# A dense layer of one fused kernel: two x buffers split a block ahead, outputs that run two slices behind across blocks, gate logits as split products

## Chip, cores and metric

The kernel runs on one core of one Trainium2 chip. The metric is the device time of one execution in microseconds (us); lower is better.

## What is computed

The program is three layers in a row on 4608 rows (8 sequences of 576) of width 512. The change touches the second layer, and the gate logits of the third, which are computed inside the loops of the second.

```
attn_out = linear attention with feature maps          # (4608, 512), called x below
h   = x @ w_in                                         # 512 -> 2048
g   = h * cos(h)
x2  = g @ w_out                                        # 2048 -> 512
logits = x2 @ w_gate + modality_bias[modality_id]      # 8 experts
e_idx  = argmax(logits);  gate = softmax(logits)[e_idx]
out[rows of e] = gate * (relu(x2 @ w1[e]) @ w2[e])     # per expert
```

## The kernel before

Products of matrices run on TensorE (PE) with operands split in two: a value v becomes hi (v rounded to the type float32r) and lo = v - hi, and three products hi*hi, hi*lo, lo*hi stand for one float32 product. The weights of the dense layer (`win_s`, `wout_s`) were split during the attention.

**The dense layer** goes through nine blocks of 512 rows, and each block through FT = 16 slices of 128 hidden features. For slice f of block i:

- `hidden(i, f)` on PE (line 719): 12 products into one of three PSUM banks `ps_h`.
- ScalarE (ACT) line 810 scales h to turns with rounding; VectorE (DVE) lines 945, 950, 953, 958 reduce the angle; ACT line 818 takes the sine (the cosine of h); DVE line 964 multiplies, giving g.
- ACT line 800 (`g_high`) rounds g to `g_hi`, DVE line 935 (`g_low`) subtracts to `g_lo`.
- `outputs(i, f)` on PE (line 733): 12 products, accumulated over the 16 slices in the four banks `ps_y`.

PE issues `hidden(f)`, then `outputs(f - 2)`. At the end of a block it issues `outputs(14)`, then `hidden(i + 1, 0)`, then `outputs(15)`. ACT issues, per slice: `g_high` of the slice before, the turns, the sine, a rounding copy for the expert weights. DVE issues: `g_low` of the slice before, the four angle steps, the product g.

**Beside this**, in each of the first eight blocks, one expert's weights are loaded (line 622, 16 pieces of 256 KB into `e_raw`), split by ACT (line 824) and GpSimd (POOL, line 678, `e_split`), and stored to DRAM (line 608). SyncE (SP) issues all these transfers in order. A piece of the next block's x (line 633) comes into one buffer `x_raw`; at slice 15 it is split: ACT rounds two halves to `x_hi` (line 783), POOL (line 647) and DVE (line 920) subtract for `x_lo`. There is one `x_hi` and one `x_lo`.

**The gate logits** of the block before are made in slices 2 to 11: `ps_y` is copied to `x2` at slice 0 by ACT (793, 794) and DVE (930, 931); PE transposes a column group (`x2_transpose`, line 693) at slices 2, 4, 6, 8; ACT copies it to `x2T` (line 776); PE multiplies by the gate weights in float32 (`logit_product`, line 698) at slices 3, 5, 7, 9; DVE adds (845, 848). At slice 11 DVE chooses the expert (`choose`, from line 870), at 12 it counts (`count`, line 886).

The order on every engine is the order of these Python loops; engines meet by semaphores. Blocks 1 to 7 are one hardware loop.

Of the kernel before, what the change touches and what calls it, by code (L numbers as in the profile page):

```python
# [7 lines left out]
def attention_then_two_moe_layers(  # L8
# [29 lines left out]
    P = 128  # L38
# [37 lines left out]
    with ctx:  # L76
# [425 lines left out]
        with ExitStack() as a:  # L502
# [16 lines left out]
            x2 = sb("x2", [P, BT, DM])  # L519
            x2T = sb("x2T", [P, DM])  # L520
            logitsT = sb("logitsT", [P, BLK])

            x2_flat = x2[:, :, :].rearrange("p j d -> p (j d)")
# [8 lines left out]
            numbers_i = x2_flat[:, free:free + N_ALL].bitcast(I32)  # L532
            biased = sb("biased", [P, BT, NE])
            top4 = sb("top4", [P, BT])
            e_raw = [sb(f"e_raw{i}", [P, 512]) for i in range(2)]
# [8 lines left out]
            xlo_dve = sem("xlo_dve")  # L544
            h_done = sem("h_done")
# [19 lines left out]
            x2T_copied = sem("x2T_copied")  # L565
# [8 lines left out]
            SET_UP_STEPS = 7  # L574
            XP = 2
            ROUTE_STEPS = 5 + BT
# [10 lines left out]
            def blocks(eng, body):  # L587

                body(0, True, True)
                with eng.Fori(1, NBLK - 1) as i:  # L590
                    body(i, True, False)
                body(NBLK - 1, False, False)

            with nc.Block() as block:

                @block.sync
                def _(sp):
# [12 lines left out]
                    def store_x2(i):  # L610

                        sp.wait_ge(x2_act, i + 1)
                        sp.wait_ge(x2_dve, i + 1)
                        sp.dma_start(x2_blocks[i, :, :, :], x2[:, :, :]).then_inc(x2_stored, 16)

                    def body(i, split, first):
                        for f in range(PIECES):
                            if split:

                                wait(sp, elo_done, PIECES * i + f - 1)  # L620
                                src = w1_v[i, f // 2, f % 2, :, :] if f < W1P else w2_v[i, f - W1P, :, :]
                                sp.dma_start(e_raw[f % 2][:, :], src).then_inc(raw_in[f % 2], 16)
                            if f >= 2 and split:
                                store(i, f - 2)
                            elif f < 2 and not first:
                                store(i - 1, PIECES - 2 + f)
                            if f == 2 and not first:
                                store_x2(i - 1)
                            if f == PIECES // 2 and split:

                                sp.wait_ge(xlo_pool, i + 1)
                                sp.wait_ge(xlo_dve, i + 1)
                                sp.dma_start(x_raw, x_blocks[:, :, bass.ds((i + 1) * BLK, BLK)]).then_inc(x_in, 16)

# [9 lines left out]
                def _(pool):  # L644
                    def split_rows(i):
                        pool.wait_ge(xhi_done, 2 * i + 1)
                        nc.gpsimd.tensor_tensor(x_lo[:, 0:XP, :], x_raw[:, 0:XP, :], x_hi[:, 0:XP, :].bitcast(F32),  # L647
                                                ALU.subtract).then_inc(xlo_pool, 1)

                    split_rows(0)  # L650

                    for s in range(2):
                        pool.wait_ge(xo_stored[s], 16 * (PAIRS // 2))
# [13 lines left out]
                    iota(numbers_i[:, N_ORG:N_ALL], [[P, RT]], -int(SKIP), 1)  # L667
                    pool.wait_ge(numbers_made, 5)
# [3 lines left out]
                    with pool.Fori(0, NE) as e:  # L672
                        for f in range(PIECES):
                            if f == PIECES - 1:
                                split_rows(e + 1)

                            pool.wait_ge(ehi_done, PIECES * e + f + 1)
                            nc.gpsimd.tensor_tensor(e_split[f % 2][:, 1, :], e_raw[f % 2][:, :],  # L678
                                                    e_split[f % 2][:, 0, :].bitcast(F32),
                                                    ALU.subtract).then_inc(elo_done, 1)  # L680

                @block.tensor
                def _(pe):
                    def x2_transpose(i, c, bank=ps_t, once_added=True):

                        if c == 0:
                            pe.wait_ge(x2_act, i)
                            pe.wait_ge(x2_dve, i)
# [7 lines left out]
                    def logit_product(i, c, rows=x2T, bank=ps_t, alone=True):  # L696
                        pe.wait_ge(x2T_copied, KD * i + c + 1)
                        nc.tensor.matmul(bank[0:NE, :], gate_w[:, c, :], rows[:, :],
                                         start=(alone or c == 0), stop=(alone or c == KD - 1)).then_inc(logit_done, 1)
# [8 lines left out]
                    def hidden(i, f):  # L708

                        wait(pe, g_done, FT * i + (-3 if f == 0 else 0 if f < 3 else f - 1 if f == FT - 1 else f - 2))  # L710
                        for c in range(KD):

                            if f == 0 and c == 0:
                                pe.wait_ge(xlo_pool, i + 1)
# [744 lines left out]
```

## Time and profile before

| what | us |
|---|---|
| median of 3 runs (lowest to highest) | 1858.65 (1857.53 to 1860.46) |
| the profiled execution: device time | 1856.88 |
| its span, first to last instruction | 1855.2 |
| PE busy in the span | 1769.2 (95%) |
| DVE, ACT, POOL busy | 1138.8, 757.9, 393.4 |
| granted TensorE clock in the dense layer's blocks 1 to 8 | 1.00 of full speed |

The attention fills the first 434 us, the dense layer runs from there to about 1306 us, routing and the experts take the rest. In the rows below a line begins with the time from the span's start and the duration, both in us; a bracket at the end is the time that the engine sat idle before it and what ended that.

### The profile page before, as it was taken

What the parts mean: (1) busy time and instruction counts of PE and PEld (TensorE: products, weight loads), DVE (VectorE), ACT (ScalarE), POOL (GpSimd) and SP (SyncE); (2) the same over time, 40 slices, a digit from 0 to 9 for tenths busy, and PEclk for the clock granted to TensorE, in tenths of its full rate; (3) what the DMA queues carried; (4) which work ended last, traced back from release to release, by engine and by line L of the source; (5) the groups of instructions that cost most, each with busy time, mean ns of one, the idle gap of its engine ahead of it and who ended that gap; (6) DMA issues with size and microseconds to landing.
All of it is one profiled execution on the core that took longest, in us unless ns stands there. A gap on an engine that the chain in (4) does not pass through costs nothing. (4 is left out here: it accounts for less than half of the span.)

```text
span 1855.2 us, 30417 instructions
## 1 busy us (share of the span) xinstructions
PE 1769.2 (95%) x9360; PEld 1423.2 (77%) x9361; DVE 1138.8 (61%) x1792; ACT 757.9 (41%) x1689; POOL 393.4 (21%) x516
## 2 busy tenths in 40 slices
PE   8999999996999999999999999999589999999997
PEld 7888888885777777777777777778378888888885
DVE  6888888885776777777777777766622222222222
ACT  6677777763444444444444444433111111111111
POOL 2222222222222222222222222200211121122121
PEclk9999999998999999999999999999889999999999
DMA  4444434432444443434353535300564115111510
GB/s 152 157 130 142 153 124 150 145 105 81 165 152 156 157 159 142 158 141 161 124 191 119 181 124 185 122 35 1 204 257 184 45 45 216 40 45 40 216 46 28
DMA packets 75924, 239.96 MB, mean 129 GB/s; under 512 B 9390, under 2 KB 9518, under 8 KB 70768
## 3 DMA queue, kind: packets, MB, share of 16 engines
q1 hardware_dynamic: 66928, 209.87, 32.5%
q0 software_dynamic: 8960, 29.63, 4.5%
q8 instruction: 20, 0.33, 0.1%
q14 instruction: 16, 0.13, 0.0%
HBM read 144.04 MB, written 96.21 MB: 129 GB/s over the span
## 5 line engine op out<-in xcount | busy, mean ns | idle before, releaser
L719 PE MATMUL ps_h<-x_hi,w_in_split 128*128 128x512 f32 x1152 | 390.2, 400 | 15.8 <-POOL x_lo L647 11.3
L733 PE MATMUL ps_y<-w_out_split,g_hi 128*128 128x512 f32 x1152 | 357.3, 391 | 11.7 <-DVE g_lo L935 11.7
L719 PEld LDWEIGHTS ps_h<-x_hi,w_in_split 128*128 128x128 f32 x1152 | 217.5, 189 | 93.6 <-issue 27.8
L678 POOL TENSOR_TENSOR e_split<-e_raw,e_split 128x512 fp32r<-128x512 f32 x128 | 165.5, 1293 | 579.0 <-ACT e_split L824 579.0
L733 PEld LDWEIGHTS ps_y<-w_out_split,g_hi 128*128 128x128 f32 x1152 | 214.7, 188 | 63.9 <-DVE g_lo L935 19.8
L818 ACT ACTIVATE angle<-angle,half_pi 128x512 f32<-128x512 f32 x144 | 104.3, 724 | 375.2 <-DVE angle L958 375.2
L719 PE MATMUL ps_h<-x_lo,w_in_split 128*128 128x512 f32 x576 | 225.8, 392 | 0.0
L733 PE MATMUL ps_y<-w_out_split,g_lo 128*128 128x512 f32 x576 | 224.5, 390 | 0.0
L1240 PE MATMUL ps_out<-w_sb,t_hi 128*128 x624 | 199.4, 400 | 1.8 <-DVE t_lo L1407 1.8
L1227 PE MATMUL ps_hid<-w_sb,r_hi 128*128 x624 | 175.8, 404 | 2.6 <-DVE r_lo L1387 1.7
L935 DVE TENSOR_TENSOR g_lo<-g,g_hi 128x512 fp32r<-128x512 f32 x144 | 130.8, 908 | 74.4 <-ACT g_hi L800 70.1
L964 DVE TENSOR_TENSOR g<-ps_h,angle 128x512 f32<-128x512 f32 x144 | 99.5, 691 | 104.9 <-ACT angle L818 104.9
L338 PE MATMUL ps_kv<-vv,kp 128*128 128x128 f32 x1280 | 154.0, 276 | 0.0
L482 DVE RECIPROCAL rden<-rden 128x288 f32<-128x288 f32 x64 | 125.0, 1953 | 42.1 <-ACT rden L423 42.1
L338 PEld LDWEIGHTS ps_kv<-vv,kp 128*128 128x128 f32 x1280 | 148.7, 193 | 0.0
L1227 PEld LDWEIGHTS ps_hid<-w_sb,r_hi 128*128 128x128 f32 x624 | 115.2, 190 | 28.6 <-issue 3.3
L1240 PEld LDWEIGHTS ps_out<-w_sb,t_hi 128*128 128x128 f32 x624 | 114.2, 188 | 26.9 <-issue 2.0
L1402 DVE TENSOR_SCALAR place<-ps_out,gates 128x512 f32<-128x512 f32 x39 | 29.3, 751 | 171.4 <-PE ps_out L1240 171.4
L1395 DVE TENSOR_SCALAR place<-ps_hid 128x512 f32<-128x512 f32 x39 | 27.0, 692 | 169.6 <-PE ps_hid L1227 169.6
L409 ACT ACTIVATE kp<-ps_k,place 128x128 f32<-128x128 f32 x288 | 109.3, 379 | 49.6 <-DVE place L455 24.7
L733 PEld LDWEIGHTS ps_y<-w_out_split,g_lo 128*128 128x128 f32 x576 | 108.1, 188 | 22.8
L1280 ACT ACTIVATE t_hi<-ps_t 128x512 fp32r<-128x512 f32 x78 | 42.4, 595 | 202.1 <-PE ps_t L1251 202.1
(167 smaller groups left out, 2928.3 us busy)
## 6 DMA issues: line engine op xcount, KB each, us to landing
expert_weights_split<-e_split SPq DMA_DIRECT2D x128, 512.0 KB, 3.8
w_sb<-expert_weights_split SPq DMA_DIRECT2D x40, 1024.0 KB, 6.2
e_raw<-in_moe_w SPq DMA_DIRECT2D x128, 256.0 KB, 3.0
vv<-in_v_pad SPq DMA_DIRECT2D x32, 640.0 KB, 3.8
place<-in_qk_t SPq DMA_DIRECT2D x16, 576.0 KB, 5.9
qk<-in_qk_t SPq DMA_DIRECT2D x16, 576.0 KB, 6.0
x_transposed<-room POOLq DMA_DIRECT2D x32, 288.0 KB, 5.6
place<-x_transposed SPq DMA_DIRECT2D x9, 1024.0 KB, 7.5
```

The costliest lines, as they stand in the source:

```text
L338: ins = nc.tensor.matmul(ps_kv[:, at:at + P], kp[mpar][:, (SPLIT - 1) * h + x, s, :], vv[mpar][:, SPLIT * h + x, :], start=(x == 0), stop= ...
L409: nc.scalar.activation(kp[p][:, at, 0, :], src, ACT.Exp, bias=k_neg[p][:, at:at + 1])
L482: nc.vector.reciprocal(rden[c][:, :], rden[c][:, :]).then_inc(rden_done, 1)
L678: nc.gpsimd.tensor_tensor(e_split[f % 2][:, 1, :], e_raw[f % 2][:, :], e_split[f % 2][:, 0, :].bitcast(F32), ALU.subtract).then_inc(elo_do ...
L719: ins = nc.tensor.matmul(ps_h[bank(f)][:, :], w, x[:, c, :], start=(c == 0 and w is hi and x is x_hi), stop=(c == KD - 1 and w is lo))
L733: ins = nc.tensor.matmul(ps_y[j][:, :], x, wout_s[:, f, s, :], start=(f == 0 and n == 0), stop=(f == FT - 1 and n == 2))
L818: nc.scalar.activation(angle[f % 2][:, :], angle[f % 2][:, :], ACT.Sin, bias=half_pi[:, 0:1], scale=-1.0).then_inc(cos_done, 1)
L935: nc.vector.tensor_tensor(g_lo[f % 3][:, :], g[f % 2][:, :], g_hi[f % 3][:, :].bitcast(F32), ALU.subtract).then_inc(glo_done, 1)
L964: nc.vector.tensor_tensor(g[b][:, :], ps_h[bank(f)][:, :], angle[b][:, :], ALU.mult).then_inc(g_done, 1)
L1227: ins = nc.tensor.matmul(ps_hid[h][:, :], x[:, c, :], w(2 * c + h, s), start=(c == 0 and n == 0), stop=(c == KD - 1 and n == 2))
L1240: ins = nc.tensor.matmul(ps_out[:, :], x[:, c, :], w_down(W1P + c, s), start=(c == 0 and n == 0), stop=(c == KF - 1 and n == 2))
L1280: nc.scalar.activation(t_hi[:, 4 * b:4 * b + 4, :].rearrange("p c r -> p (c r)"), ps_t2[b][:, :], ACT.Copy).then_inc(thi_done, 1)
```

## The change

Six things are done together. x_hi and x_lo get two buffers each; the next block's x is loaded at slice 2 straight into the other `x_lo` and split in four pieces at slices 4, 6, 8, 10, each by one ACT copy and one POOL subtraction in place. PE issues `outputs(i - 1, 14)` and `outputs(i - 1, 15)` behind `hidden(i, 0)` and `hidden(i, 1)` of the next block; the copies of `ps_y` move to slice 1. The logits become two float32r products of split rows (`xt_hi`, `xt_lo`) with gate weights padded to 128 columns (hi in 0 to 7, lo in 8 to 15, zeros behind), which adds a DVE subtraction for each column group (line 879 of the new file) and one addition in `choose`. The steps move: transposes at slices 3, 5, 7, 9, products at 4, 6, 8, 10; the ACT copy of the transposed rows stands ahead of the weight copy, and the DVE addition of logits ahead of g. To make room, g is written over the angle, `g_hi` and `g_lo` have two buffers, `x2` lies in the old x buffer, and the expert pieces are loaded into the low half of `e_split`, so that a load waits for the store of the piece two before. The first block's x is split in four pieces by DVE and POOL in turn. The hardware loop holds two blocks.

```diff
-            x_hi = sb("x_hi", [P, KD, BLK], F32R)
-            x_lo = sb("x_lo", [P, KD, BLK], F32R)
+            x_hi = [sb(f"x_hi{i}", [P, KD, BLK], F32R) for i in range(2)]
+            x_lo = [sb(f"x_lo{i}", [P, KD, BLK], F32R) for i in range(2)]
-            g = [sb(f"g{i}", [P, BLK]) for i in range(2)]
-            g_hi = [sb(f"g_hi{i}", [P, BLK], F32R) for i in range(3)]
-            g_lo = [sb(f"g_lo{i}", [P, BLK], F32R) for i in range(3)]
+            g = angle
+            g_hi = [sb(f"g_hi{i}", [P, BLK], F32R) for i in range(2)]
+            g_lo = [sb(f"g_lo{i}", [P, BLK], F32R) for i in range(2)]
...
-            TRANSPOSE_AT = [2 + 2 * c for c in range(KD)]
-            PRODUCT_AT = [3 + 2 * c for c in range(KD)]
-            TURN_AT = 2 * KD + 2
+            SPLIT_AT = [4 + 2 * c for c in range(KD)]
+            TRANSPOSE_AT = [3 + 2 * c for c in range(KD)]
+            PRODUCT_AT = [4 + 2 * c for c in range(KD)]
+            TURN_AT = 3 + 2 * KD
...
-                                wait(sp, elo_done, PIECES * i + f - 1)
+                                wait(sp, e_stored[f % 2], 16 * (PIECES // 2 * i + f // 2))
-                                sp.dma_start(e_raw[f % 2][:, :], src).then_inc(raw_in[f % 2], 16)
-                            if f >= 2 and split:
-                                store(i, f - 2)
+                                sp.dma_start(e_split[f % 2][:, 1, :].bitcast(F32), src).then_inc(raw_in[f % 2], 16)
+                            if f and split:
+                                store(i, f - 1)
...
                         for f in range(PIECES):
-                            if f == PIECES - 1:
-                                split_rows(e + 1)
+                            if f in SPLIT_AT:
+                                split_rows(e + 1, 1 - b, SPLIT_AT.index(f))
...
-                        nc.tensor.matmul(bank[0:NE, :], gate_w[:, c, :], rows[:, :],
+                        for n, x in enumerate(rows):
+                            ins = nc.tensor.matmul(bank[:, :], gate_s[:, c, :], x[:, :],
...
-                        outputs(i, FT - 2)
-                        if split:
-                            hidden(i + 1, 0)
-                        outputs(i, FT - 1)
+                            if f >= 2:
+                                outputs(i, f - 2)
+                            elif not first:
+                                outputs(i - 1, FT - 2 + f)
...
+                    def x2T_low(i, c, rows=(xt_hi, xt_lo), bank=ps_t):
+                        dve.wait_ge(xt_hi_done, KD * i + c + 1)
+                        nc.vector.tensor_tensor(rows[1][:, :], bank[:, :], rows[0][:, :].bitcast(F32),
+                                                ALU.subtract).then_inc(xt_lo_done, 1)
```

On ACT, in the loop over blocks, the slice with the transposed rows (`x2T` before, `xt_hi` now) and the start of the next one stood so before (slice 2 into 3):

```order
L818 ACTIVATE angle0<-angle0,half_pi 128x512
L821 ISA
L824 ACTIVATE e_split0<-e_raw0 128x512
L775 REGISTER_ALU
L776 ACTIVATE x2T<-ps_t 128x512
L800 ACTIVATE g_hi2<-g0 128x512
L807 REGISTER_ALU
L810 ACTIVATE turns1<-ps_h0 128x512
L818 ACTIVATE angle1<-angle1,half_pi 128x512
```

and stands so now (slice 3 into 4):

```order
L852 ACTIVATE angle1<-angle1,half_pi 128x512
L807 REGISTER_ALU
L808 ACTIVATE xt_hi<-ps_t 128x512
L858 ACTIVATE e_split1<-e_split1 128x512
L830 ACTIVATE g_hi1<-angle1 128x512
L839 REGISTER_ALU
L844 ACTIVATE turns0<-ps_h1 128x512
L811 ISA
L812 ACTIVATE x_hi0<-x_lo0 128x512
L852 ACTIVATE angle0<-angle0,half_pi 128x512
```

The copy of the transposed rows moved from behind the weight copy (`e_split`) to ahead of it, and a quarter of the x split came in between the turns and the sine of the next slice.

On POOL, the end of the loop over blocks, slices 14 and 15, before:

```order
L678 TENSOR_TENSOR e_split0<-e_raw0,e_split0 128x512
L646 ISA
L647 TENSOR_TENSOR x_lo<-place,x_hi 128x1024
L677 REGISTER_ALU
L678 TENSOR_TENSOR e_split1<-e_raw1,e_split1 128x512
```

and slices 3 to 6 of a block now:

```order
L702 TENSOR_TENSOR e_split1<-e_split1 128x512
L659 ISA
L660 TENSOR_TENSOR x_lo0<-x_lo0,x_hi0 128x512
L701 REGISTER_ALU
L702 TENSOR_TENSOR e_split0<-e_split0 128x512
L701 REGISTER_ALU
L702 TENSOR_TENSOR e_split1<-e_split1 128x512
L659 REGISTER_ALU
L660 TENSOR_TENSOR x_lo0<-x_lo0,x_hi0 128x512
```

One subtraction of 1024 columns once a block became four of 512 columns, in every second slice from 4 to 10; DVE has none of them after the first block.

## Rows read from the trace of the kernel before

**Rows 1.** The windows view, one block, slice 0 to slice 0: busy us (x instructions).

```profile
632.05:728.77 96.72, 95.23 (x414) 73.81 (x413) 70.39 (x114) 43.08 (x74) 23.11 (x17) 1.00 0.44 152
```

**Rows 2.** Line 931, the last copy of a block's outputs: its view by source.

```profile
L931 DVE COPY x<-ps_y x9: 679/681/682, 535.3 to 1304.5; 128x512 f32<-128x512 f32 x9
```

**Rows 3.** The timeline of PE around a transposition and a logit product.

```profile
639.22 0.60 PE L693 MATMUL ps_t<-ident,x 128*128 128x128 f32 x4
...
639.89 0.40 PE L719 MATMUL ps_h<-x_lo,w_in_split 128*128 128x512 f32 x1
...
644.90 0.39 PE L733 MATMUL ps_y<-w_out_split,g_lo 128*128 128x512 f32 x1
645.22 1.03 PE L698 MATMUL ps_t<-x2T,gate_w 128*8 128x512 f32 x2
646.17 0.50 PE L719 MATMUL ps_h<-x_hi,w_in_split 128*128 128x512 f32 x1
646.51 0.39 PE L719 MATMUL ps_h<-x_lo,w_in_split 128*128 128x512 f32 x1
```

**Rows 4.** The waits view of PE: total us, times, longest.

```profile
PE ps_y L733 <- DVE g_lo L935: 11.7, 19, 1.6
PE ps_h L719 <- POOL x_lo L647: 11.3, 1, 11.3
```

**Rows 5.** The timeline of DVE, ACT and POOL through one plain slice.

```profile
615.53 0.41 DVE L945 TENSOR_SCALAR turns<-turns 128x512 f32<-128x512 f32 x1
...
618.52 0.62 ACT L824 ACTIVATE e_split<-e_raw 128x512 fp32r<-128x512 f32 x1
...
619.21 1.29 POOL L678 TENSOR_TENSOR e_split<-e_raw,e_split 128x512 fp32r<-128x512 f32 x1 [4.15 <-ACT e_split L824]
...
619.92 0.58 ACT L810 ACTIVATE turns<-ps_h 128x512 f32<-128x512 f32 x1
...
620.04 1.01 DVE L935 TENSOR_TENSOR g_lo<-g,g_hi 128x512 fp32r<-128x512 f32 x1 [0.70 <-ACT g_hi L800]
...
620.98 0.41 DVE L945 TENSOR_SCALAR turns<-turns 128x512 f32<-128x512 f32 x1
```

**Rows 6.** The timeline of DVE from slice 11 to 13, choice and count between.

```profile
693.41 0.43 DVE L945 TENSOR_SCALAR turns<-turns 128x512 f32<-128x512 f32 x1 [0.38 <-ACT turns L810]
...
706.79 0.42 DVE L945 TENSOR_SCALAR turns<-turns 128x512 f32<-128x512 f32 x1
```

**Rows 7.** The timeline of ACT: the copy of the transposed rows, and what follows.

```profile
644.48 0.58 ACT L776 ACTIVATE x2T<-ps_t 128x512 f32<-128x512 f32 x1
644.96 0.62 ACT L800 ACTIVATE g_hi<-g 128x512 fp32r<-128x512 f32 x1
```

**Rows 8.** The timeline of POOL and DVE at the split of x, slice 15.

```profile
621.52 2.40 POOL L647 TENSOR_TENSOR x_lo<-place,x_hi 128x1024 fp32r<-128x1024 f32 x1 [1.01 <-ACT x_hi L783]
...
622.15 2.32 DVE L953 SCALAR_TENSOR_TENSOR angle<-turns,angle 128x512 f32<-128x512 f32 x1
```

**Rows 9.** The timeline of DVE and POOL in the routing, behind the dense layer.

```profile
1332.05 0.41 DVE L1346 TENSOR_TENSOR of_tile<-slot_f,room 128x258 f32<-128x258 f32 x1
...
1332.60 0.62 POOL L1144 TENSOR_TENSOR at_tile<-of_tile,room 128x258 f32<-128x258 f32 x1 [1.29 <-DVEq L1348]
1332.61 0.89 DVE L1349 TENSOR_TENSOR at_tile<-of_tile,room 128x258 f32<-128x258 f32 x1
...
1333.17 0.80 POOL L1144 TENSOR_TENSOR at_tile<-of_tile,gate 128x258 f32<-128x258 f32 x1
```

**Rows 10.** The timeline of POOL and DVE at one conversion in block 0.

```profile
466.07 1.30 POOL L678 TENSOR_TENSOR e_split<-e_raw,e_split 128x512 fp32r<-128x512 f32 x1 [4.15 <-ACT e_split L824]
...
466.93 0.48 DVE L906 CAST x<-x 128x36 f32<-128x36 int32 x1
```

**Rows 11.** The DMA view: issues, KB each, median us to landing.

```profile
expert_weights_split<-e_split SPq DMA_DIRECT2D x128, 512.0 KB, 3.8
...
e_raw<-in_moe_w SPq DMA_DIRECT2D x128, 256.0 KB, 3.0
```

More of the change, by code:

```diff
@@ L531, in attention_then_two_moe_layers @@
             free += RT * NE
-            numbers_i = x2_flat[:, free:free + N_ALL].bitcast(I32)
+            numbers_i = turns[1][:, 0:N_ALL].bitcast(I32)
             biased = sb("biased", [P, BT, NE])
             top4 = sb("top4", [P, BT])
-            e_raw = [sb(f"e_raw{i}", [P, 512]) for i in range(2)]
             e_split = [sb(f"e_split{i}", [P, 2, 512], F32R) for i in range(2)]
@@ L819, in body @@
                                                  scale=-1.0).then_inc(cos_done, 1)
+                            if not first and f in TRANSPOSE_AT:
+                                copy_x2T(i, TRANSPOSE_AT.index(f))
                             if split:
                                 act.wait_ge(raw_in[f % 2], 16 * (PIECES // 2 * i + f // 2 + 1))
-                                wait(act, e_stored[f % 2], 16 * (PIECES // 2 * i + f // 2))
-                                nc.scalar.activation(e_split[f % 2][:, 0, :], e_raw[f % 2][:, :], ACT.Copy).then_inc(ehi_done, 1)
-                            if not first and f in TRANSPOSE_AT:
-                                copy_x2T(i, TRANSPOSE_AT.index(f))
-                        g_high(i, FT - 1)
-                    act.sem_inc(x2T_copied, KD)
-                    split_rows(0)
+                                nc.scalar.activation(e_split[f % 2][:, 0, :], e_split[f % 2][:, 1, :].bitcast(F32),
+                                                     ACT.Copy).then_inc(ehi_done, 1)
+                        if not split:
+                            g_high(i, FT - 1)
+                    act.sem_inc(xt_hi_done, KD)
+                    act.wait_ge(x_in, 16)
+                    for c in range(KD):
+                        split_first(c)
                     blocks(act, body)
@@ L902, in make_constants @@
                         then(nc.vector.memset(cum[:, 0:BT, :], 0.0))
-                        then(nc.vector.memset(logitsT[:, :], 0.0))
                         dve.wait_ge(small_in, 32)
@@ L927, in copy_x2, with body @@
                         dve.wait_ge(x2_stored, 16 * (i + 1))
-                        dve.wait_ge(numbers_done, 2)
-                        nc.vector.tensor_copy(x2[:, 2, :], ps_y[2][:, :])
-                        nc.vector.tensor_copy(x2[:, 3, :], ps_y[3][:, :]).then_inc(x2_dve, 1)
+                        for j in (2, 3):
+                            nc.vector.tensor_copy(x2[:, j, :], ps_y[j][:, :]).then_inc(x2_dve, 1)
                     def g_low(i, f):
                         dve.wait_ge(ghi_done, FT * i + f + 1)
-                        nc.vector.tensor_tensor(g_lo[f % 3][:, :], g[f % 2][:, :], g_hi[f % 3][:, :].bitcast(F32),
+                        nc.vector.tensor_tensor(g_lo[f % 2][:, :], g[f % 2][:, :], g_hi[f % 2][:, :].bitcast(F32),
                                                 ALU.subtract).then_inc(glo_done, 1)
-                    def body(i, split, first):
+                    def body(i, half, split, first):
                         for f in range(FT):
@@ L943, in body @@
                                 g_low(i, f - 1)
+                            elif not first:
+                                g_low(i - 1, FT - 1)
                             dve.wait_ge(scaled, t + 1)
```

234 lines of the change are left out of this document (137 added, 97 removed).

## The prediction

> **What bounds the kernel now.** I read the page first (PE is busy in 95% of the span), then the windows view by blocks, the waits view of PE, and the timelines of single slices. A block of the dense layer lasts 96.7 us, and PE is busy in 95.2 of them [rows 1]; the reader should see that DVE, at 70.4, is far from full there. The copies of line 931 give the frame: nine of them, from 535.3 to 1304.5 [rows 2].
>
> PE's 96.7 us can be taken apart. From the second product behind a transposition (639.89) to the last of the slice (644.90) there are 22 products, so one takes 0.228 [rows 3]; 384 of them take 87.5. Four transposed tiles cost 639.89 - 639.22 - 0.23 = 0.44 in PE's stream, five times a block: 2.2. A float32 logit product costs 646.51 - 644.90 - 2 x 0.228 = 1.15, four times: 4.6. That makes 94.3, and 2.4 are left for waits. The waits view names them: `outputs` waits for `g_lo` 19 times, 11.7 us [rows 4]; these and the waits for x_lo lie at the end of a block, where `outputs(14)`, the new block's `hidden` and `outputs(15)` follow each other without a slice of distance.
>
> **The second chain.** A busy share does not show that ACT, DVE and POOL form a chain nearly as slow as PE. In a plain slice DVE's line 945 starts at 615.53 and again at 620.98: 5.45 us [rows 5], against 24 x 0.228 = 5.47 on PE. It runs: sine, weight copy on ACT (to 619.14), POOL's subtraction (to 620.50), `g_lo`, the four angle steps, the next sine. POOL is in it because `g_lo`, with two inputs in SBUF, ends at 621.05, 0.55 after POOL, however early it was issued [rows 5]. The same is seen at the split of x: line 953 took 2.32 and ended 0.55 after POOL's 2.40 [rows 8]. DVE operations that read PSUM show no such wait. Choice and count together make two slices last 706.79 - 693.41 = 13.38 instead of 10.90 [rows 6].
>
> **The change, part by part.**
>
> PE. The four logit products become eight products of ordinary size: 8 x 0.228 = 1.8 instead of 4.6, 2.8 less a block. Outputs two slices behind, and x split early, take away the 2.4 of waits. PE alone would need 87.5 + 2.2 + 1.8 = 91.5, which is 5.2 less a block. If a padded product of split rows still took 1.15, PE would need 94.3, which the next paragraph covers.
>
> The chain. Every quarter of x on POOL meets a slice behind a transposition. In slices 3, 5, 7, 9 ACT's copy of the transposed rows now stands ahead of the weight copy; it takes 0.48 of ACT's time from start to start [rows 7], and POOL, `g_lo` and all behind them come that much later: +0.48. Before, it stood behind the weight copy, where it was covered by POOL's work. The extra DVE subtraction reads PSUM and falls into the time in which `g_lo` waits for POOL: 0, and at most 0.7 if that cover went.
>
> In slices 4, 6, 8, 10 ACT rounds a quarter of x between turns and sine, where it waits for DVE anyway: 0. POOL then subtracts 512 columns, 1.29 as its weight piece [rows 5]. When? Counted from the start of the weight copy: POOL is free again at +1.98 (620.50 against 618.52), `g_lo` holds DVE until +2.53, and line 945 follows. ACT goes on at some 0.5 per instruction (weight copy, `g_hi`, turns, then 0.62 for the quarter), so POOL's input is there at about +2.2. POOL is thus waiting while `g_lo` runs, and line 945 is issued behind it. Who goes first? In the routing both engines stand in the same position with parts exchanged: DVE's line 1349 is issued at 1332.61 while POOL runs, POOL's next operation starts at 1333.17, DVE ends at 1333.50, 0.28 after POOL's first one, and POOL's second takes 0.80 instead of 0.62 [rows 9]. The engine that waited went ahead of the next operation of the engine that had run. So POOL should go before line 945. Is line 945, with one input, held up? The nearest row is the conversion of 36 values, one input in SBUF: it took 0.48 and ended at 467.41, just behind POOL's 467.37 [rows 10]. It waited. So I take that line 945 waits: an operation that has waited ends sooner than alone by some 0.14 (line 1349: 0.28 against 0.41 of line 1346 of the same size), so POOL ends 1.15 behind `g_lo`, line 945 0.28 later, against 0.34 now: +1.1, less the 0.07 by which line 945 starts ahead of the recorded end of `g_lo` [rows 5]: +1.0. The bounds are 0 (line 945 goes first or isn't held, and line 953 finds POOL nearly done) and 1.3 (a full piece).
>
> The rule of the Trainium skill, in "SBUF — State Buffer", section "Who interferes with whom", speaks against this change: a tensor_scalar between SBUF tiles can take both read ports, and then it contends with GpSimd like an operation with two inputs, the first to issue holding them for the whole instruction. By that rule line 945 is held, which is the 95.9 below; no row here shows a tensor_scalar of 512 columns beside POOL, and without the rule the chain would need 91.8.
>
> Sum of the chain in a block from 1 to 7: five plain slices 27.25; slice 1 with the copies of `ps_y`, 5.65 (two of 0.68 [rows 2], 0 to 1.4 more than a plain one, 0.2 taken since `g_lo` waits for POOL there too); choice and count 13.38 (the added operation falls into their wait for POOL); four pairs of 2 x 5.45 + 0.48 + 1.0 = 12.4, 49.6. Together 95.9. That is above PE's 91.5: **the chain becomes the bound**, and the block goes from 96.7 to 95.9, 0.8 less.
>
> Seven periods between the copies of blocks 0 and 7: -6. The start: PE waited 11.3 for POOL's first half of x_lo [rows 4]; now a DVE piece of 0.7 behind half an ACT piece stands there instead of 2.40 [rows 8]: -2. Block 0 has quarters but no transposed rows, and POOL comes after line 945 there, so only line 953 is late: 4 x 0.3 = +1. The last block has no weight pieces and so no POOL in the chain; it has PE's 2.8 and 2.4 to gain and must work off PE's lag behind the chain, up to 4: -1. The tail's four products lose 0.7 each and get a subtraction of 0.7 each: 0. Moved transfers: x is loaded 13 slices earlier and needed at slice 4, behind cover; the rest of SP's queue is in the rival below. **Sum: -8, so 1849 us** against the profiled 1856.9. The median of the runs, 1858.65, lies 1.8 above that execution, so a median may come out 1 or 2 higher; the range has room for it. About 0.2%, 3.7 us, is what a measurement of this kernel can tell from no change.
>
> **Rivals.**
>
> *POOL's quarters cost nothing.* Line 945 goes first, or isn't held with one input. Then a pair costs 11.4 to 11.8 (up to 0.4 for line 953), the chain 91.8 to 93.5, and PE 91.5. The block takes about 93, 3.7 less; with seven periods, -26, and the ends, -2: about 1829. For it: no row shows line 945 beside POOL, and `g_lo` and 945 follow without a gap. Against: rows 9 and 10.
>
> *Slower: the expert pieces wait for their stores.* A piece is now loaded into the buffer from which the piece two before is stored. One round: weight copy and POOL 2.0 [rows 5], two issues about 0.4, store 3.8, load 3.0 [rows 11], together 9.2, against 10.9 for two plain slices. It decides when the two transfers together take over 1.7 longer, as beside the 1 MB loads and stores of x and x2, which now both start at slices 2 to 4. If landings grow to 9.5 together, a round takes 11.9 and adds 1.0 to each of three pairs of plain slices: +3 a block, 2.2 more than now, +15 in seven and -2 at the ends: about 1870. Half of that growth, +1.5 a block, gives 1860. Against it: the medians leave room, and stretched slices leave more.
>
> *No difference.* A pair costs the full 1.3 and the lag is carried into the last block: 96.7 a block, ends 0: 1857.
>
> **How the numbers follow.** The forecast (1841 to 1854) has 0.50, the cheap quarters 0.27, no difference 0.11, the slow transfers 0.12. The range from 1826 to 1859 takes in the first three and leaves out the slow rival and the fringes. Faster by over 0.2%: 0.40 of the forecast's 0.50 and all 0.27, 0.67. Within 0.2%: 0.10 and 0.08 of the third case, 0.18. Slower: 0.12 and 0.03, 0.15.
>
> **What would show it.** In the new profile: eight products instead of four long ones; no wait of `outputs` at a block's end; PE waiting in slices 4 to 10 instead, in `logit_product` or `outputs`, for DVE. Line 945 in slices 4, 6, 8, 10 lasting 1.2 to 1.5 and ending just behind POOL's quarter, and the copies of `ps_y` 95.9 apart. Line 945 at 0.42 everywhere and copies 93 apart would prove the first rival; ACT's weight copy waiting for a DMA, the second. A period under 91.5 would refute the whole division of PE's time.

## The result, and the profile after

The changed kernel takes 1847.63 us (median of 5 runs, 1845.83 to 1851.65), the kernel before 1857.53 beside it (5 runs, 1855.8 to 1860.46): a ratio of 0.9948 with a 95% interval of 0.9931 to 0.9965, so about 10 us less. The forecast was 1849. The profiled execution of the changed kernel is its longest, 1851.65 (span 1849.9); there the attention took 2.3 longer (ACT's first x_hi at 433.2 instead of 430.9), so the two traces are compared from that point on. From the first x_hi to the start of the last copy of `ps_y` the dense layer takes 864.0 us instead of 873.6.

The windows view by blocks of the changed kernel (from slice 0 to slice 0 on DVE, blocks 0 to 8; the columns are from, to, length, then the busy time of PE, PEld, DVE, ACT and POOL, the granted clock, DMA share and GB/s) answers to [rows 1]:

```profile
440.03:530.13 90.10, 86.74 (x377) 69.44 (x376) 65.02 (x102) 41.18 (x69) 26.52 (x20) 1.00 0.39 143
530.13:625.16 95.03, 92.65 (x410) 75.95 (x409) 73.92 (x118) 43.38 (x74) 26.00 (x20) 0.98 0.43 155
625.16:722.16 97.00, 95.18 (x422) 78.15 (x421) 73.55 (x119) 43.49 (x74) 26.00 (x20) 0.98 0.43 158
722.16:818.20 96.04, 91.77 (x408) 74.05 (x407) 75.66 (x118) 42.36 (x74) 26.52 (x20) 1.00 0.41 148
818.20:916.12 97.92, 94.32 (x419) 76.10 (x418) 75.29 (x119) 42.37 (x74) 26.50 (x20) 1.00 0.43 156
916.12:1012.13 96.01, 91.65 (x406) 73.99 (x407) 75.63 (x119) 42.36 (x74) 26.52 (x20) 1.00 0.41 148
1012.13:1108.26 96.13, 92.94 (x414) 75.22 (x413) 75.63 (x119) 42.37 (x74) 26.51 (x20) 1.00 0.43 153
1108.26:1203.42 95.16, 91.76 (x410) 74.42 (x409) 75.75 (x118) 42.38 (x74) 26.51 (x20) 1.00 0.42 152
1203.42:1288.18 84.76, 83.78 (x379) 69.05 (x378) 61.43 (x113) 31.78 (x51) 0.00 (x0) 1.00 0.05 19
```

Blocks 3, 5 and 6 last 96, as the forecast had it, though PE needs far less; blocks 2 and 4 are 1 to 2 longer, blocks 1 and 7 are shorter by 1, and blocks 1 and 2 show a granted clock under 1. The same windows of the kernel before, for blocks 0, 1 and 8:

```profile
440.57:531.69 91.12, 85.94 (x371) 68.66 (x370) 66.43 (x105) 41.11 (x67) 23.10 (x17) 1.00 0.42 142
531.69:628.44 96.75, 95.23 (x413) 73.79 (x413) 70.38 (x113) 43.07 (x72) 23.09 (x17) 1.00 0.44 152
1208.79:1295.51 86.72, 86.72 (x380) 67.94 (x380) 58.98 (x106) 31.79 (x51) 0.00 (x0) 1.00 0.05 19
```

The waits view of PE over the dense layer, after:

```profile
PE ps_t L726 <- DVE xt_lo L879: 20.7, 23, 2.2
PE ps_h L753 <- DVE x_lo L961: 9.2, 1, 9.2
...
PE ps_y L766 <- DVE g_lo L975: 3.6, 4, 1.9
```

Against [rows 4], the wait of `outputs` for `g_lo` fell from 11.7 to 3.6 and the wait for the first x from 11.3 to 9.2. A new one, of the logit products for the low half of the transposed rows, is larger than both gains together. It costs nothing by itself as long as another chain is slower, and the timeline of DVE, ACT and POOL through slices 5 and 6 of block 3 shows that chain (line 987 is line 945 of before):

```profile
751.07 0.42 DVE L987 TENSOR_SCALAR turns<-turns 128x512 f32<-128x512 f32 x1
...
754.05 0.58 ACT L808 ACTIVATE xt_hi<-ps_t 128x512 fp32r<-128x512 f32 x1
...
754.53 0.62 ACT L858 ACTIVATE e_split<-e_split 128x512 fp32r<-128x512 f32 x1
...
755.23 1.29 POOL L702 TENSOR_TENSOR e_split<-e_split 128x512 fp32r<-128x512 f32 x1 [4.63 <-ACT e_split L858]
...
755.70 1.37 DVE L975 TENSOR_TENSOR g_lo<-angle,g_hi 128x512 fp32r<-128x512 f32 x1 [0.23 <-ACT g_hi L830]
...
756.75 1.46 POOL L660 TENSOR_TENSOR x_lo<-x_lo,x_hi 128x512 fp32r<-128x512 f32 x1 [0.24 <-ACT x_hi L812]
756.99 1.51 DVE L987 TENSOR_SCALAR turns<-turns 128x512 f32<-128x512 f32 x1
...
763.53 0.42 DVE L987 TENSOR_SCALAR turns<-turns 128x512 f32<-128x512 f32 x1
```

Slice 5 (751.07 to 756.99) lasts 5.92, which is 5.45 and the copy's 0.48 ahead of the weight copy. Slice 6 (756.99 to 763.53) lasts 6.54: line 987 takes 1.51 instead of 0.42 and ends at 758.50, 0.29 behind the end of POOL's quarter at 758.21. The pair makes 12.46, forecast 12.4. In blocks 3 to 7 line 987 is held like this in all four slices with a quarter, in blocks 1 and 2 only in slice 4.

### The profile page after: what moved, and what is told of

Same layout as the page of the kernel before. It is cut to its first block and busy times, and to the rows that moved or that the text cites. A ratio compares the mean times of both kernels' runs of the same rounds, so it can differ in the third digit from the quotient of the medians.

```text
span 1849.9 us, 30187 instructions
## 1 busy us (share of the span) xinstructions
PE 1752.5 (95%) x9360; PEld 1440.0 (78%) x9361; DVE 1175.4 (64%) x1829; ACT 755.5 (41%) x1707; POOL 421.0 (23%) x544
## 5 line engine op out<-in xcount | busy, mean ns | idle before, releaser
L753 PE MATMUL ps_h<-x_hi,w_in_split 128*128 128x512 f32 x1152 | 383.7, 394 | 9.9 <-DVE x_lo L961 9.2
L702 POOL TENSOR_TENSOR e_split<-e_split 128x512 fp32r<-128x512 f32 x128 | 165.5, 1293 | 539.5 <-ACT e_split L858 539.5
L975 DVE TENSOR_TENSOR g_lo<-angle,g_hi 128x512 fp32r<-128x512 f32 x144 | 143.2, 995 | 78.4 <-ACT g_hi L830 71.6
L1006 DVE TENSOR_TENSOR angle<-ps_h,angle 128x512 f32<-128x512 f32 x144 | 99.6, 691 | 88.5 <-ACT angle L852 88.5
L753 PEld LDWEIGHTS ps_h<-x_lo,w_in_split 128*128 128x128 f32 x576 | 108.8, 189 | 21.3
```

Of the source, the lines that this page charges most:

```text
L702: nc.gpsimd.tensor_tensor(e_split[f % 2][:, 1, :], e_split[f % 2][:, 1, :].bitcast(F32), e_split[f % 2][:, 0, :].bitcast(F32), ALU.subtrac ...
L753: ins = nc.tensor.matmul(ps_h[bank(f)][:, :], w, x[:, c, :], start=(c == 0 and w is hi and x is x_hi[b]), stop=(c == KD - 1 and w is lo))
L975: nc.vector.tensor_tensor(g_lo[f % 2][:, :], g[f % 2][:, :], g_hi[f % 2][:, :].bitcast(F32), ALU.subtract).then_inc(glo_done, 1)
L1006: nc.vector.tensor_tensor(g[b][:, :], ps_h[bank(f)][:, :], angle[b][:, :], ALU.mult).then_inc(g_done, 1)
```

## The experiments

All times are medians beside runs of the kernel before on the same chip; those lay between 1856.67 and 1859.04. Where nothing else is said, the edit is made on the changed kernel, and its 1847.63 (ratio 0.9948) is the value to compare with. Where an edit moves that by only 3 to 4 us (E1, E4, E7), the two intervals overlap, so there the reading rests on the traces.

**E1, the copy of the transposed rows behind the weight copy.**

```diff
-                            if not first and f in TRANSPOSE_AT:
-                                copy_x2T(i, TRANSPOSE_AT.index(f))
                             if split:
...
+                            if not first and f in TRANSPOSE_AT:
+                                copy_x2T(i, TRANSPOSE_AT.index(f))
```

> Against the changed kernel (1851.65 us in its profiled execution, block periods of 95.0 to 97.9). Theory: ACT, POOL and DVE set the pace; the copy of the transposed rows ahead of the weight copy costs 0.48 in each of four slices, and it also makes POOL's quarter of x come before line 987 (turns). With the copy behind the weight copy, the quarter comes about 0.5 later, after line 987 has begun: line 987 takes 0.42 everywhere instead of 1.51 in four slices, and a block falls by 2.0 to 2.6, the whole by 14 to 18 us. Rival A, PE sets the pace: no change (within 2 us). Rival B, the position of the copy counts but the quarter still goes ahead of line 987: 4 x 0.48 a block, 13 us at most, with line 987 still at 1.51.

Measured: 1844.21 (5 runs), ratio 0.9925 [0.9912, 0.9938]. Line 987 is held nowhere any more (28 possible places, 22 in the changed kernel, none here), so the chain of the forecast is open, and yet only 3.4 came of it, where 14 to 18 were expected. PE is why: with the copy later, so is `xt_lo`. The waits view of PE, E1:

```profile
PE ps_t L726 <- DVE xt_lo L879: 16.9, 8, 2.5
```

One wait stands in slice 4 of each block: 2.2 to 2.5 in blocks 1 to 7, 0.4 in the last. Behind them PE sets the pace. In five of these blocks (1, 2, 4, 6, 7) something follows the wait. The windows view of E1, block 3, which has none of it, and a stretch behind the wait in block 4:

```profile
721.38:815.27 93.89, 90.32 (x404) 73.60 (x404) 71.33 (x119) 43.39 (x74) 25.88 (x20) 1.00 0.43 151
...
837.00:844.00 7.00, 7.00 (x26) 5.57 (x26) 4.56 (x8) 2.19 (x4) 2.58 (x2) 0.79 0.82 303
```

The granted clock is 0.79 over this stretch: part of it ran at 1.2 instead of 2.4 GHz, though PE is busy all the time. The timeline of PE there, E1:

```profile
836.57 0.79 PE L726 MATMUL ps_t<-xt_hi,gate_s 128*128 128x512 f32 x1 [2.26 <-DVE xt_lo L879]
...
837.59 1.05 PE L766 MATMUL ps_y<-w_out_split,g_hi 128*128 128x512 f32 x2
838.44 0.63 PE L766 MATMUL ps_y<-w_out_split,g_lo 128*128 128x512 f32 x1
...
841.48 0.39 PE L753 MATMUL ps_h<-x_hi,w_in_split 128*128 128x512 f32 x1
841.71 0.40 PE L753 MATMUL ps_h<-x_lo,w_in_split 128*128 128x512 f32 x1
```

After a wait of 2.26 the products follow each other at (838.44 - 837.59) / 2 = 0.43, and at 841.48 at 0.23 again. A block with such a stretch lasts 95.5 here (1 and 6), one without 93.9 (3 and 5). The same stretch stands in blocks 1 and 2 of the changed kernel; there it costs nothing net, since DVE then comes late to POOL's quarters and line 987 isn't held in slices 6, 8 and 10. Those blocks are even shorter by 1 than their like without it (95.0 against 96.0, and 97.0 against 97.9 with a second cause below).

**E2, the quarters of x one slice later.**

```diff
-            SPLIT_AT = [4 + 2 * c for c in range(KD)]
+            SPLIT_AT = [5 + 2 * c for c in range(KD)]
```

> The four quarters of x are split in slices 5, 7, 9, 11 instead of 4, 6, 8, 10; nothing else. Theory: behind a slice without a transposed copy, POOL's quarter comes after line 987 has begun, so line 987 is no longer held (0.42 instead of 1.51), only line 994 by 0.2 to 0.4; the 0.48 of the copy stays. A block falls by 2.2 to 2.8, the whole by 15 to 18 us. Rival A, PE sets the pace: within 2 us. Rival B, the quarters cost the same wherever they stand (their time on the shared port counts, not their place): within 3 us.

Measured: 1840.4 (4 runs), ratio 0.9904 [0.989, 0.9918]. Line 987 is free everywhere, and line 994 (the angle step with two inputs in SBUF) takes 1.22 instead of 0.69 beside a quarter, as the timeline of POOL and DVE in slice 7 of block 3 shows for E2:

```profile
760.54 1.29 POOL L660 TENSOR_TENSOR x_lo<-x_lo,x_hi 128x512 fp32r<-128x512 f32 x1 [1.05 <-ACT x_hi L812]
761.16 1.22 DVE L994 SCALAR_TENSOR_TENSOR angle<-turns,angle 128x512 f32<-128x512 f32 x1
```

Blocks 1 and 3, without a stretch at the lower clock, last 93.7, which is the fall of 2.3 that was expected. Blocks 5 and 6, with one, last 95.2 and 95.4: there, as in E1, PE's wait for `xt_lo` (14.3 in 8 waits) and the stretch behind it set the pace. So 7.2 came of the expected 15 to 18.

**E3, DVE's steps written out.**

```diff
-                    blocks(dve, body)
+                    for i in range(NBLK):
+                        body(i, i % 2, i < NBLK - 1, i == 0)
```

> Only DVE's hardware loop over blocks is written out (nine blocks in a row); the other engines keep theirs. Theory: the jump back at the end of blocks 2 and 4 costs DVE some 3.4 us from branch to first instruction in the changed kernel (0.33 in the kernel before, whose loop is half as long), which lengthens those two blocks by 1.9 each, since the chain through DVE sets the pace: 3 to 4 us less in all, and no block over 96.2. Rival, PE sets the pace or written-out code costs as much elsewhere: within 1 us.

Measured: 1841.27 (5 runs), ratio 0.991 [0.9897, 0.9923]. All blocks from 2 to 6 last 95.1, though line 987 is held in 25 places, and the dense layer falls from 864.0 to 855.8, more than expected. Two things went. The first is the jump back of DVE's loop, seen in the timeline of DVE at the end of block 2 in the changed kernel:

```profile
717.94 0.69 DVE L1006 TENSOR_TENSOR angle<-ps_h,angle 128x512 f32<-128x512 f32 x1 [0.79 <-ACT angle L852]
721.55 0.69 DVE L975 TENSOR_TENSOR g_lo<-angle,g_hi 128x512 fp32r<-128x512 f32 x1 [2.92 <-issue]
722.16 0.42 DVE L987 TENSOR_SCALAR turns<-turns 128x512 f32<-128x512 f32 x1
```

Line 975 stands at 721.55 instead of about 719.3, and the slice lasts 7.33 instead of 5.45; the same in block 4. That is the 1.9 by which these two blocks are longer. The second is smaller: the choice takes 6.33 instead of 6.47 and the count 6.26 instead of 6.90, 0.8 per block. In the loop, the count's dependent additions show 0.25 each of waiting for the one before (4.5 us in 18 waits); written out, that row is gone. The loop takes the places of its rows and the values of its waits from registers, the written-out code from constants; which of these the 0.25 belongs to isn't shown.

**E4, one logit product instead of two** (the product of the rows' low half is left out, so the logits lack it).

```diff
-                        for n, x in enumerate(rows):
+                        for n, x in enumerate(rows[0:1]):
```

> The product of the lo half of the transposed rows with the gate weights is left out (one product a column group instead of two), so the logits lack that part. PE has 4 x 0.23 less a block, 7 to 8 us in all. Theory, the chain through ACT, POOL and DVE sets the pace: 0 to 1.5 us less (only the last block, which has no weight pieces, follows PE). Rival A, PE sets the pace: 7 to 8 us less.

Measured: 1844.01 (6 runs), ratio 0.9923 [0.991, 0.9936]: 3.6 less. PE has 4 x 0.228 = 0.91 less per block, 7 in eight blocks; half of it reaches the time, more than the theory's 0 to 1.5. By the trace it comes from the last block, 1.0 shorter, and from blocks 1, 5 and 7 (94.1, 94.1 and 93.0 between the copies). These three are the blocks with a stretch at the lower clock, in which PE runs late enough that line 987 is held only once: block 1 had the stretch in the changed kernel too and falls from 95.0 to 94.1, just PE's 0.9, while blocks 5 and 7 had none there. Where line 987 is held four times, blocks stay at 96.0 (97.7 and 98.0 with the jump), as the theory has it.

**E6, the logit products behind `outputs(f - 2)`.**

```diff
-                            if not first and f in PRODUCT_AT:
-                                logit_product(i, PRODUCT_AT.index(f))
                             if f >= 2:
                                 outputs(i, f - 2)
...
+                            if not first and f in PRODUCT_AT:
+                                logit_product(i, PRODUCT_AT.index(f))
```

> One edit on the changed kernel: the logit products issued behind outputs(f-2) instead of ahead of it. Theory (the chain of ACT, DVE and POOL bounds from block 3 on): PE's wait for xt_lo goes (20.7 us over the dense layer in the changed kernel's trace), but the time does not follow it, because line 987 stays held in slices 4, 6, 8 and 10; only the two blocks whose slice 4 lasts longer behind PE's wait give back 1 to 2 each: 1844 to 1849. Rival (PE's wait for xt_lo is what bounds the changed kernel): the 20.7 comes off nearly whole, 1827 to 1833.

Measured: 1848.57 (5 runs), ratio 0.9947 [0.9935, 0.996], no difference. The waits view of PE, E6:

```profile
PE ps_h L753 <- DVE angle L1006: 10.2, 15, 0.7
...
PE ps_t L726 <- DVE xt_lo L879: 4.6, 14, 0.4
```

The wait for `xt_lo` fell from 20.7 to 4.6 and the lower clock appears nowhere in blocks 1 to 8, but nothing is gained: line 987 is now held in all 28 places, and blocks 1 to 6 last 96.0 to 96.1 (98 with the jump). This is the theory's cleanest sign that the chain bounds the changed kernel: 16 us are taken off one wait of PE, and 10.2 come back in a wait for another step of the chain (0.7 in the changed kernel).

**E7, float32 logit products as before** (with them the subtraction for `xt_lo` and the added step of `choose` go), the rest of the change kept.

```diff
-            xt_hi = sb("xt_hi", [P, BLK], F32R)
+            xt_hi = sb("xt_hi", [P, BLK])
...
-                        for n, x in enumerate(rows):
-                            ins = nc.tensor.matmul(bank[:, :], gate_s[:, c, :], x[:, :],
...
+                        ins = nc.tensor.matmul(bank[0:NE, :], gate_w[:, c, :], rows[:, :],
+                                               start=(alone or c == 0), stop=(alone or c == KD - 1))
```

> The split-gate logits taken out of the changed kernel: one float32 product per quarter as before, its rows copied by ACT in one piece ahead of the weight copy, no subtraction of the low half and no second logit row in the choice; the early split of x, the double buffer and the late outputs stay. Theory: PE has 2.8 more per block, 94.3, still under the chain's 95 to 96, and the copy ahead and the held line 987 are unchanged; the time stays within 3 of the changed kernel, 1845 to 1851, with PE's wait in the slices with a product smaller by about as much as the products got longer. Rival (PE sets the block): 2.8 more in each of eight blocks, about 1868 to 1871.

Measured: 1851.22 (6 runs), ratio 0.9967 [0.9955, 0.9979], 3.6 above the changed kernel: blocks 1 to 6 last 96.0 and 98.0 as in E6, and against E6 the difference lies in the last one (87.6 between the copies, 83.7 in E6), where POOL has no pieces and PE leads. Against the changed kernel, whose last block takes 85.8, one half lies there and the other in blocks 1 and 2, which have no stretch at the lower clock here. In the other blocks the chain hides the whole 2.8 that the split logits save on PE.

**E8, the old order at a block's end.**

```diff
-                            elif not first:
-                                outputs(i - 1, FT - 2 + f)
...
-                        if not split:
-                            outputs(i, FT - 2)
-                            outputs(i, FT - 1)
+                        outputs(i, FT - 2)
+                        if split:
+                            hidden(i + 1, 1 - b, 0, False)
+                        outputs(i, FT - 1)
```

> The order at a block's end put back as before: outputs(14), the new block's hidden(0), outputs(15), all before the block is over, with g_high and g_low of slice 15 there; the early split, the split-gate logits and the copies ahead stay. Theory (chain): the waits at the block's end come back on PE, up to 2.4 per block, but PE has 91.5 + 2.4 = 93.9 against the chain's 95 to 96, so the block grows by 0 to 1: 1847 to 1855. Rival (PE sets the block, so each wait counts): 2.4 in each of eight blocks, 1864 to 1868.

Measured: 1857.21 (11 runs), ratio 0.9995 [0.9986, 1.0004]: 9.6 above the changed kernel, the whole gain gone, and between the two values that were expected. On ACT and DVE `g_high` and `g_low` of slice 15 stand back at the block's end too. The timeline of ACT and DVE around the end of block 3, E8 (its line 983 is line 987 above):

```profile
817.40 0.63 ACT L831 ACTIVATE g_hi<-angle 128x512 fp32r<-128x512 f32 x1 [0.23 <-DVE angle L1002]
818.06 1.02 DVE L973 TENSOR_TENSOR g_lo<-angle,g_hi 128x512 fp32r<-128x512 f32 x1 [0.70 <-ACT g_hi L831]
819.57 0.60 ACT L843 ACTIVATE turns<-ps_h 128x512 f32<-128x512 f32 x1 [1.54 <-PE ps_h L753]
820.20 0.43 DVE L983 TENSOR_SCALAR turns<-turns 128x512 f32<-128x512 f32 x1 [1.12 <-ACT turns L843]
```

`hidden` of the new block stands behind `outputs(14)`, which waits for `g_lo`; so ACT waits 1.54 for the new slice, and slice 15 lasts 6.5 to 6.7 instead of 5.45 in six of eight blocks (7.6 instead of 7.3 in the two with the jump). The slice behind the jump, too, lasts 6.4 and 6.1 there instead of 5.5, with PE idle for 1.7 and 1.5 before the first product of its line 753, which the view puts down to no wait but to issue. The boundary is thus no matter of PE's time alone: it puts PE into the chain once a block. The theory had PE's waits hidden under the chain and missed that. In the two profiled executions the dense layer differs by 6.4 (870.4 against 864.0). The medians are 9.6 apart, since the execution of the changed kernel lies 4.0 above its median, 2.3 of it in the attention, and that of E8 1.6 below its own; where those lie in the other runs isn't shown.

**E5, three edits together**: E1, E3 and E6.

> Three edits on the changed kernel at once: ACT's copy of the transposed rows behind the weight copy, DVE's steps of the dense layer written out instead of a loop over pairs of blocks, and the logit products issued behind outputs(f-2) of their slice instead of ahead of it. Theory: in the changed kernel three things stand above PE's own work, one behind the other: line 987 held by POOL's quarter (gone with the copy behind), the jump back of DVE's loop (1.9 in each of two blocks, gone), and PE's wait for xt_lo in slice 4 with the stretch at half clock behind it (gone, since outputs(f-2) covers the subtraction). Then PE's own 91.5 per block is all that is left: about 92 per block, so the dense layer from x_hi to the last copy falls from 864.0 to 832 to 838, and the kernel to 1814 to 1822. Rival: the chain still bounds, at 95.1 per block as in the kernel written out alone, since ACT's copy and quarter only move within ACT's own load: 1839 to 1842. A third value, 1828 to 1834, would say that the chain without the held line is itself about 93.5 per block.

Measured: 1814.39 (5 runs, 1812.52 to 1815.96), ratio 0.9766 [0.9753, 0.9778]. Alone, the edits gave 3.4, 6.4 and -0.9; together they give 33. The windows view of E5, blocks 3 and 4:

```profile
709.45:800.71 91.26, 91.26 (x414) 75.52 (x413) 70.90 (x119) 43.16 (x74) 25.94 (x20) 1.00 0.44 161
800.71:891.97 91.26, 91.26 (x414) 75.55 (x413) 70.80 (x118) 43.18 (x74) 25.93 (x20) 1.00 0.46 161
```

PE is busy from end to end at the full clock, and 91.26 is the 91.5 that the prediction worked out for PE alone.

**E9, E1 and E6 without E3.**

> Two edits on the changed kernel: ACT's copy of the transposed rows behind the weight copy, and the logit products behind outputs(f-2); DVE's loop over pairs of blocks stays. Theory: each edit alone gave little (1844.2 and 1848.6) because each uncovers the other's limit, the held line 987 and PE's wait for xt_lo; together they leave PE's own 91.3 per block, with DVE's jump back of 1.9 in two blocks partly worked off by the slack of the chain: 1814 to 1820. Rival: the loop of DVE is a limit of its own, beside the other two (it gave 6.4 alone): 6 more than with all three edits, about 1820 to 1823. A second rival, that the two edits simply add up (3.4 less and 0.9 more): about 1845.

Measured: 1817.52 (5 runs), ratio 0.9788 [0.9774, 0.9801]. These two edits carry 30 of the 33; blocks 1 to 6 last 91.1 to 91.4, and 93.2 to 93.3 where DVE jumps back. The count's slow additions, which still stand here, are hidden under PE.

**E11, on E6, POOL's quarters cut to 32 columns** (the other columns of the low half stay unsplit; with it the experts' rows change and the part behind the dense layer takes 581.5 instead of 551.2, so the dense layer is what to read).

```diff
-                        nc.gpsimd.tensor_tensor(x_lo[b][:, c, :], x_lo[b][:, c, :].bitcast(F32),
-                                                x_hi[b][:, c, :].bitcast(F32), ALU.subtract).then_inc(xlo_pool, 1)
+                        nc.gpsimd.tensor_tensor(x_lo[b][:, c, 0:32], x_lo[b][:, c, 0:32].bitcast(F32),
+                                                x_hi[b][:, c, 0:32].bitcast(F32), ALU.subtract).then_inc(xlo_pool, 1)
```

> The kernel with the logit products behind outputs(f-2) (1848.6, line 987 held 28 times of 28), with POOL's quarter of the split of x cut from 512 to 32 columns; the other columns of the low half stay unsplit. The copy of the transposed rows stays ahead. Theory: the 1.0 that POOL's quarter adds to slices 4, 6, 8 and 10 goes, and with it the bound: 96.0 falls to 92 per block, with the copy's 0.48 still in it, and the jump back of DVE's loop stays: 1820 to 1827. Rival: line 987 is only where the wait shows, and the slices would last as long without it (the copy ahead, or POOL's weight pieces, set the pair): 1840 to 1848.

Measured: 1849.36 in all; the dense layer 834.4 instead of the 863.8 of E6. The timeline of POOL and DVE in slice 6 of block 3, E11, and the windows view of that block:

```profile
749.90 0.43 POOL L660 TENSOR_TENSOR x_lo<-x_lo,x_hi 128x32 fp32r<-128x32 f32 x1 [0.23 <-ACT x_hi L812]
750.14 0.47 DVE L987 TENSOR_SCALAR turns<-turns 128x512 f32<-128x512 f32 x1
...
716.34:808.23 91.89, 90.64 (x407) 74.37 (x408) 71.49 (x118) 42.37 (x74) 22.45 (x20) 1.00 0.43 154
```

Line 987 takes 0.47, slice 6 lasts 5.51 instead of 6.54, and the block 91.9 instead of 96.0. Four holds of 1.04 make up the 4.1 per block: this is the price that the prediction took as 1.0.

**E10, on E5, one logit product** (as in E4).

> The kernel with all three edits (1814.4), with the product of the low half of the rows left out, so that each quarter has one logit product instead of two; the logits lack the low half's part. Theory: PE bounds that kernel, so 4 x 0.228 = 0.91 per block comes off in about eight blocks: 1806 to 1809. Rival: the chain bounds it too by now (91.3 is near the 91.0 to 91.8 of the chain without held lines), so nothing or little comes off: 1812 to 1815. On the changed kernel the same edit gave 3.6, where the chain bounds most blocks.

Measured: 1805.78 (5 runs), ratio 0.9725 [0.9712, 0.9739], 8.6 less than E5 (7.6 by the ratios, 7.3 in the dense layer of the two traces), where the same edit gave 3.6 on the changed kernel. So PE bounds E5.

**E12, on E9, DVE's loop over single blocks.**

```diff
-                    blocks(dve, body)
+                    body(0, 0, True, True)
+                    with dve.Fori(1, NBLK - 1) as i:
+                        body(i, 0, True, False)
+                    body(NBLK - 1, 0, False, False)
```

> The kernel with the copy behind and the late logit products (1817.5), with DVE's hardware loop over single blocks (blocks 1 to 7, about 160 rows of DVE each) as in the kernel before, instead of over pairs of blocks (about 330 rows); nothing else, DVE's steps don't depend on the buffer. Theory: the jump back takes 3.4 because the pair's body is long, and 0.33 for a body of one block; slice 15 of blocks 2 and 4 falls from 7.2 to 7.4 to 5.45, and the kernel comes to 1814 to 1815.5, as with DVE written out. Rival: every jump back takes about 3.4 in this kernel, since what stands around the loop has changed (DVE no longer waits for x at a block's end): slice 15 then lasts about 7.3 in all of blocks 1 to 6, and the kernel takes 1820 to 1827.

Measured: 1815.94 (5 runs, 1813.44 to 1817.11), ratio 0.9768 [0.9755, 0.9781]. That is 1.6 under E9, a little less than expected; in the traces the dense layer takes 828.6 instead of 831.9. The timeline of DVE at the end of block 2, E12:

```profile
708.45 0.69 DVE L1006 TENSOR_TENSOR angle<-ps_h,angle 128x512 f32<-128x512 f32 x1 [0.79 <-ACT angle L852]
709.92 0.94 DVE L975 TENSOR_TENSOR g_lo<-angle,g_hi 128x512 fp32r<-128x512 f32 x1 [0.78 <-ACT g_hi L830]
```

The 2.92 "issue" of the changed kernel at this place is gone. Slice 15 lasts 5.45 in every block, and the blocks 91.1 to 91.3. From the branch to the next instruction of DVE the trace has 0.32 to 0.33 at each of the six jumps, with 186 instructions from jump to jump; in the changed kernel 3.40 and 3.33, with 369. ACT's loop over pairs, with 277, takes 0.25.

## Why the prediction was right, point by point

- **PE's own need** (91.5 a block): 91.26 in E5. The division of PE's time held.
- **The chain becomes the bound** (95.9 a block): blocks 3, 5 and 6 last 96.0 to 96.1. E6 shows that PE's waits don't count there, E11 that the chain does.
- **Line 987 held** (+1.0 a time): 1.04 in E11, ending 0.29 behind POOL where 0.28 was forecast. The row of 36 converted values [rows 10] and the order of turns in the routing [rows 9] were the right analogies. The rule of the Trainium skill ("SBUF — State Buffer", "Who interferes with whom") that the prediction weighed agrees: a tensor_scalar between SBUF tiles took 1.51 behind a quarter of 1.46, and 0.47 behind one of 0.43. The rival of free quarters is refuted.
- **The copy ahead** (+0.48): 5.92 - 5.45 = 0.47. Choice and count: 13.37, forecast 13.38.
- **The sum by places**, of -8: the start, from the first x_hi to slice 0, gave 2.8 (forecast 2); block 0 gave 1.0 (forecast 1 the other way: the quarters did cost 4 x 0.25, but slice 15's boundary, 7.47 before and 5.45 now, was not credited); seven blocks gave 7 x 96.73 - 673.3 = 3.8 (forecast 6); the last block 2.0 (forecast 1). Together 9.6, so two errors of about 2 (block 0, the seven blocks) nearly cancel: that the sum came this close is in part luck. The two limits of a block, 95.9 and 91.5, are no luck: each was measured by itself (96.0 and 91.26).
- **What the sum lacked**: the jump back of DVE's loop, 1.9 in each of two blocks, which took 3.8 of the forecast 6. That the loop holds two blocks was known; what its jump costs was not asked. PE's wait in `logit_product` was named beforehand as what would show, and in the changed kernel it costs nothing (E6), but its size, 20.7, and the lower clock behind it were not worked out: the added subtraction was costed by what it takes DVE, not by who waits for its result. E1 and E2 failed on that.
- **Slower by the expert pieces**: refuted. Landings became shorter, by the DMA view of the changed kernel against [rows 11]:

```profile
expert_weights_split<-e_split SPq DMA_DIRECT2D x128, 512.0 KB, 2.6
e_split<-in_moe_w SPq DMA_DIRECT2D x128, 256.0 KB, 2.6
```

ACT never waits for a piece. **No difference** is refuted by the interval.
- **Which part of the change gains**: undone one by one, the order at the block's end is worth 9.6 (E8) and the split logits 3.6 (E7). The prediction credited both to PE; the first really acts on the chain. The early split of x was not undone alone, so what it gains isn't shown; its quarters on POOL cost the 4.1 a block of E11.

Not settled: why the lower clock follows PE's wait in slice 4 in some blocks and not in others. The length of the wait alone doesn't decide it: in E1 it follows 2.24 in block 6 and not 2.46 in block 5, in the changed kernel 1.82 in block 2 and not 2.04 in block 3.

## What to carry to other kernels

When three engines run within a few per cent of each other, undoing one bottleneck shows only the distance to the next: E1 and E6 gave 3.4 and -0.9 alone and 30 together, so a fix that moves its symptom (line 987 free) without the time should be kept and combined, not dropped. Cost an added operation by who waits for its result and what stands in front of that waiter in program order, not by its own duration. When a loop's body is doubled for double buffering, let the engines that don't need the parity keep the short loop.

## What the runs showed that was not expected

The jump back of a hardware loop cost DVE 3.4 us with 369 instructions from jump to jump and 0.33 with 186 (E12), ACT 0.25 with 277. The Trainium skill states a cause in "Runtime: NRT & Kernel Launch", section "Instruction fetch mechanics": a taken branch to a target outside the two pages of instructions that are held must first fetch it. On DVE the short jump stands with 179 (before) and 186 instructions, a long one, of 2.9 to 3.6, with 357 (E7) to 369; at what length it sets in, and the fetch itself, no run here shows.

In blocks 1 to 7 TensorE's granted clock fell to its lower level for a while behind single waits of 1.8 to 2.5 us in slice 4, in the changed kernel, E1 to E4 and E8, and never in E5 to E7 and E9 to E12, where that wait is short or gone. In block 0 it fell once in E1 and once in E12, behind a wait of 1.81 for `g_lo`, and not in E3 behind 1.82. In the changed kernel a block with such a stretch was 1 shorter, not longer, since DVE then came late to POOL's quarters. Dependent small additions on DVE each waited 0.25 longer in the loop than written out (E3).
